# First head's row-maximum jobs in PSUM banks of their own, the second head's transposes set between them, queries loaded first, unread transposes on TensorE

**Trace summary.** The page is one execution under the profiler, slowest core; times in us unless marked ns, Lnnn a source line. Parts: engine busy times, 40 slices in busy tenths (PEclk is TensorE's granted clock), DMA queues, the critical chain, the costliest instruction groups (busy, mean ns, idle before and its releaser), DMA issues.

```text
span 754.8 us, 16897 instructions
## 1 busy us (share of the span) xinstructions
PE 730.2 (97%) x6404; PEld 545.3 (72%) x6404; DVE 480.5 (64%) x764; ACT 395.4 (52%) x784; POOL 477.2 (63%) x399
## 2 busy tenths in 40 slices
PE   4999999999999999999999999999999999999996
PEld 2777777776777777777777776533778888888885
DVE  7677676776776776767768746523895455454541
ACT  1566565664665655646656543313755454545452
POOL 1578878788788787887887873211784444444442
PEclk9999999999999999999999999999999999999999
DMA  3233334424425334344343208899401010101011
GB/s 101 67 91 80 104 104 135 121 90 135 118 89 149 106 105 147 93 137 117 99 133 113 79 26 311 314 388 367 162 1 43 0 43 0 42 0 42 1 42 43
DMA packets 51621, 81.82 MB, mean 108 GB/s; under 512 B 14556, under 2 KB 20572, under 8 KB 51548
## 3 DMA queue, kind: packets, MB, share of 16 engines
q1 hardware_dynamic: 51548, 80.83, 34.8%
HBM read 75.94 MB, written 4.79 MB: 107 GB/s over the span
## 4 chain that ended last, share of the span: by engine, by line
PE 86%; POOL 5%; DVE 4%; issue 2%; ACT 1%; DMA 1%; SPq 0%; POOLq 0%; DVEq 0%; ACTq 0%
PE ps L644 17%; PE ps L621 8%; PE ps L934 8%; PE ps L933 8%; PE ps L932 8%; PE ps L589 6%; PE ps L623 5%; PE ps L625 5%; PE ps L627 5%; POOL p_sum L483 4%; PE ps L655 3%; PE ps L554 2%; PE ps L820 2%; PE ps L922 2%; PE ps L846 2%
## 5 line engine op out<-in xcount | busy, mean ns | idle before, releaser
L483 POOL TENSOR_TENSOR p_sum<-p_sum,probs 128x576 f32<-128x576 f32 x158 | 234.7, 1485 | 23.2 <-ACT probs L1003 0.9
L1268 DVE TENSOR_REDUCE mx<-ps 128x2 f32<-128x1024 f32 (+1 forms) x160 | 189.4, 1218 | 81.7 <-PE ps L589 79.7
L1003 ACT ACTIVATE probs<-ps 128x576 f32<-128x576 f32 x288 | 183.8, 652 | 39.9 <-PE ps L627 26.0
L522 POOL TENSOR_TENSOR g_lo<-g_buf,g_hi 128x384 fp32r<-128x384 f32 x96 | 102.1, 1066 | 99.1 <-ACT g_hi L1164 99.1
L644 PE MATMUL ps<-probs,v_sb 128*64 128x288 f32 x1152 | 146.8, 409 | 0.1
L644 PEld LDWEIGHTS ps<-probs,v_sb 128*64 128x64 f32 x1152 | 79.9, 137 | 56.1 <-issue 5.2
L1497 DVE SCALAR_TENSOR_TENSOR v_buf<-u_buf 128x384 f32<-128x384 f32 x96 | 60.8, 634 | 87.3 <-ACT u_buf L1157 86.3
L932 PE MATMUL ps<-wo_hi,g_hi 128*128 128x512 f32 x288 | 112.9, 392 | 1.1 <-POOL g_lo L522 1.1
L934 PE MATMUL ps<-wo_lo,g_hi 128*128 128x512 f32 x288 | 113.1, 393 | 0.0
L933 PE MATMUL ps<-wo_hi,g_lo 128*128 128x512 f32 x288 | 112.9, 392 | 0.0
L1157 ACT ACTIVATE u_buf<-ps,half 128x384 f32<-128x384 f32 x96 | 55.6, 580 | 93.5 <-PE ps L922 93.5
(11 more groups left out here) (204 smaller groups left out, 1087.8 us busy)
## 6 DMA issues: line engine op xcount, KB each, us to landing
pre<-in_moe_w SPq DMA_DIRECT2D x41, 512.0 KB, 4.7
k_raw<-in_k SPq DMA_DIRECT2D x32, 288.0 KB, 3.9
v_sb<-in_v SPq DMA_DIRECT2D x32, 288.0 KB, 3.4
q_raw<-in_q SPq DMA_DIRECT2D x32, 256.0 KB, 2.6
from_x<-in_moe_w SPq DMA_DIRECT2D x9, 512.0 KB, 5.4
out<-o_stage SPq DMA_DIRECT2D x36, 128.0 KB, 2.3
p_inv<-inv_dram SPq DMA_DIRECT2D x62, 72.0 KB, 2.6
staged<-in_moe_w SPq DMA_DIRECT2D x8, 512.0 KB, 8.3
```

Source lines behind the costliest of these rows:

```text
L483: nc.gpsimd.tensor_tensor(total, total, probs[:, u, :], ALU.add).then_inc(probs_added, 1)
L1003: nc.scalar.activation(dst, ps[:, b0:b0 + 2, 0:HALF], ACT.Exp, scale=SCORE_SCALE).then_inc(exp_done, 1)
L1268: top = nc.vector.tensor_reduce(mx[0:w, NC * t:NC * t + 2], ps[0:w, b:b + 2, :], AX.X, ALU.max)
```

**Timings so far.**

| what | value |
|---|---|
| median of three runs | 756.68 us (756.43 to 756.69) |
| profiled execution, its time / its span | 756.79 us / 754.8 us |
| TensorE matmuls busy | 730.2 us, 97% |
| VectorE, ScalarE, GpSimd busy | 64%, 52%, 63% |
| TensorE matmuls busy in 0 to 25 us, by fives | 0.83, 2.06, 3.43, 3.23, 3.17 us |
| TensorE matmuls busy in 25 to 50 us | all 25 us |
| granted clock in each of these stretches | 1.00 |

**Computes.**

```python
def _attn_ref(q, k, v):                       # (4, 8, 1152, 64) each
    q_pool = q.reshape(B, H, S // 2, 2, D).mean(axis=3)
    scores = scale * np.matmul(q_pool, k.transpose(0, 1, 3, 2))
    scores = scores - np.max(scores, axis=-1, keepdims=True)
    attn = np.exp(scores)
    attn = attn / (np.sum(attn, axis=-1, keepdims=True) + 1e-09)
    return np.matmul(attn, v)
# then moe: softmax(x @ phi) over tokens and slots, 8 experts of w1, relu, w2; then g(h @ w_in) @ w_out
```

**Change tried.**

`load_q(0)` is issued ahead of `load_k(0)`. For head 0 the maximum jobs write banks 2 and 3, and 4 and 5, in turn, and wait for the rounded parts and no longer for the low parts; the end-of-sequence transposes of heads 0 and 1 go to banks 1 and 0, and head 0's turned maxima to bank 4. Head 1 is turned in two parts between head 0's maximum jobs; its low parts are formed in another order (the ends before, the main parts after head 0's maxima are placed), and head 0's first score step stands ahead of head 1's first maximum job. `warm(count, bank)` puts transposes of the identity on TensorE, 36 in all, whose results nothing reads. The rounding and low functions are split so that they can be called in parts; in the loop their order is as before.

```diff
--- before.py
+++ after.py
@@ -202,7 +202,9 @@
         def rows_of(g):
             return slice(D * g, D * g + D)
 
-        def job_bank(j):
+        def job_bank(m, j):
+            if m == 0:
+                return 2 if j % 2 == 0 else 4
             return 6 if j % 2 == 0 else 4
 
         def step_bank(n, s):
@@ -211,10 +213,12 @@
             return 2 * ((n + s) % 2)
 
         def tail_bank(m):
-            return 2 * (m % 2) + 1 if m < 2 else 2 * ((m + 1) % 2) + 1
+            if m < 2:
+                return 1 - m
+            return 2 * ((m + 1) % 2) + 1
 
         def neg_bank(m):
-            return 2 * (m % 2)
+            return 4 if m == 0 else 2 * (m % 2)
 
         def q_cols(t):
             return (t * P, P) if t < QT - 1 else (t * P, QLAST)
@@ -346,8 +350,8 @@
                     sp.dma_start(p_inv[D * h:D * h + D, :],
                                  inv_dram[:, HALF * h:HALF * h + HALF].to_broadcast([D, HALF])).then_inc(inverses_back, 16)
 
+            load_q(0)
             load_k(0)
-            load_q(0)
             load_k(1)
             load_q(1)
             load_v(0)
@@ -546,7 +550,9 @@
 
             def turn(m, j):
 
-                if m > 0:
+                if m == 1:
+                    pe.wait_ge(max_free, 1)
+                elif m > 1:
                     pe.wait_ge(max_free, JOBS * m - 1)
                 if j == 0:
                     pe.wait_ge(k_loaded, 32 * m + 32)
@@ -567,8 +573,11 @@
 
             def row_max(m, j):
 
+                if m == 0 and j in (0, QF):
+                    pe.wait_ge(rounded, 2 if j == 0 else ROUNDS)
                 if j == 0:
-                    pe.wait_ge(turn_free, 2 * m + 2)
+                    if m > 0:
+                        pe.wait_ge(turn_free, 2 * m + 2)
                 elif j == 1:
                     if m > 1:
                         pe.wait_ge(x_read, m - 1)
@@ -577,16 +586,17 @@
                 else:
                     pe.wait_ge(max_free, JOBS * m + (j - 1))
                 if j == QF:
+                    b = job_bank(m, j)
                     for t in (0, 2, 1, 3):
                         g = t // 2
-                        pe.matmul(ps[:, 6 + g, P * (t % 2):P * (t % 2) + P], q_hi[m % 2][rows_of(g), P * t:P * t + P],
+                        pe.matmul(ps[:, b + g, P * (t % 2):P * (t % 2) + P], q_hi[m % 2][rows_of(g), P * t:P * t + P],
                                   k_hi[m % 2][rows_of(g), KP:KP + P], start=True, stop=True)
-                    mm = pe.matmul(ps[:, 6, 2 * P:3 * P], q_hi[m % 2][rows_of(0), P * QF:P * QT],
+                    mm = pe.matmul(ps[:, b, 2 * P:3 * P], q_hi[m % 2][rows_of(0), P * QF:P * QT],
                                    k_hi[m % 2][rows_of(0), KP:KP + P], start=True, stop=True)
                 else:
                     t = min(j, QF)
                     for g in range(2):
-                        mm = pe.matmul(ps[:, job_bank(j) + g, :], q_hi[m % 2][rows_of(g), P * t:P * t + P],
+                        mm = pe.matmul(ps[:, job_bank(m, j) + g, :], q_hi[m % 2][rows_of(g), P * t:P * t + P],
                                        k_hi[m % 2][rows_of(g), 0:KP], start=True, stop=True)
                 mm.then_inc(max_full, 1)
 
@@ -603,8 +613,8 @@
                     pe.wait_ge(neg_free, n + 1)
                     if n > 0:
                         pe.wait_ge(turn_free, 2 * min(n + 2, HEADS))
-                if n == 0 and s == 1:
-                    pe.wait_ge(turn_free, 4)
+                if n == 0 and s == 0:
+                    pe.wait_ge(turn_free, 3)
                 if n == HEADS - 1 and s >= 2:
                     pe.wait_ge(exp_done, NT * n + max(s - 2, 0))
                 elif NT * n + s >= 2:
@@ -686,20 +696,36 @@
                               x_t[:, PAIRS * b + t, P * (QT - 1):SQ], start=(t == 0), stop=(t == KD - 1))
 
             pe.wait_ge(ident_ready, 2)
+
+            def warm(count, bank):
+                for _ in range(count):
+                    pe.transpose(ps[:, bank, 0:P], ident[:], ident[:])
+
+            warm(14, 0)
             turn(0, 0)
+            warm(3, 0)
             turn(0, 1)
-            for j in range(JOBS):
-                row_max(0, j)
+            warm(5, 0)
+            row_max(0, 0)
+            row_max(0, 1)
+            warm(6, 0)
+            row_max(0, 2)
+            turn(1, 0)
+            row_max(0, 3)
+            turn(1, 1)
+            row_max(0, 4)
+            row_max(0, 5)
             turn_neg_max(0)
-            turn(1, 0)
-            turn(1, 1)
+            warm(8, 5)
             pe.wait_ge(consts_ready, 1)
             pe.wait_ge(zeroed, 1)
             for n in range(HEADS):
                 for s in range(NT):
-                    if n + 1 < HEADS and s in JOB_STEPS:
+                    if n + 1 < HEADS and s in JOB_STEPS and (n > 0 or s > 0):
                         row_max(n + 1, JOB_STEPS.index(s))
                     scores(n, s)
+                    if n == 0 and s == 0:
+                        row_max(1, 0)
                     if n == HEADS - 1 and s == 3:
                         pe.wait_ge(phi_loaded, 16)
                         logits(0, range(0, KD // 2))
@@ -1016,10 +1042,12 @@
             def high(dst, src):
                 nc.scalar.activation(dst, src, ACT.Copy).then_inc(rounded, 1)
 
-            def round_k_q(m):
+            def round_k(m):
+                act.wait_ge(turned, 2 * m + 1)
+                high(k_hi[m % 2][:, 0:KP], ps[:, 6, :])
+
+            def round_q(m):
                 kh, qh, b = k_hi[m % 2], q_hi[m % 2], tail_bank(m)
-                act.wait_ge(turned, 2 * m + 1)
-                high(kh[:, 0:KP], ps[:, 6, :])
                 act.wait_ge(turned, 2 * m + 2)
                 high(qh[:, 0:P * QF], ps[:, 7, :])
                 high(kh[:, KP:KP + P], ps[:, b, 0:P])
@@ -1030,15 +1058,18 @@
                 nc.scalar.activation(q_pool[:, :, 1, :], q_pool[:, :, 0, :], ACT.Copy).then_inc(q_doubled, 1)
 
             double_q(0)
-            round_k_q(0)
+            round_k(0)
+            round_q(0)
             double_q(1)
-            round_k_q(1)
+            round_k(1)
+            round_q(1)
             double_q(2)
             for n in range(HEADS):
                 for s in range(NT):
                     exp_step(n, s)
                 if n + 2 < HEADS:
-                    round_k_q(n + 2)
+                    round_k(n + 2)
+                    round_q(n + 2)
                 if n + 3 < HEADS:
                     double_q(n + 3)
                 if n + 1 < HEADS:
@@ -1246,24 +1277,29 @@
             def low(dst, src, hi):
                 return nc.vector.tensor_tensor(dst, src, hi.bitcast(F32), ALU.subtract)
 
-            def low_k_q(m):
-                kh, kl, qh, ql, b = k_hi[m % 2], k_lo[m % 2], q_hi[m % 2], q_lo[m % 2], tail_bank(m)
+            def low_k(m):
                 dve.wait_ge(rounded, ROUNDS * m + 1)
-                low(kl[:, 0:KP], ps[:, 6, :], kh[:, 0:KP]).then_inc(turn_free, 1)
+                low(k_lo[m % 2][:, 0:KP], ps[:, 6, :], k_hi[m % 2][:, 0:KP]).then_inc(turn_free, 1)
+
+            def low_q(m):
                 dve.wait_ge(rounded, ROUNDS * m + 2)
-                low(ql[:, 0:P * QF], ps[:, 7, :], qh[:, 0:P * QF])
+                low(q_lo[m % 2][:, 0:P * QF], ps[:, 7, :], q_hi[m % 2][:, 0:P * QF])
+
+            def low_ends(m):
+                b = tail_bank(m)
                 dve.wait_ge(rounded, ROUNDS * m + ROUNDS)
-                low(kl[:, KP:KP + P], ps[:, b, 0:P], kh[:, KP:KP + P])
-                low(ql[:, P * QF:SQ], ps[:, b, P:P + QLAST], qh[:, P * QF:SQ]).then_inc(turn_free, 1)
+                low(k_lo[m % 2][:, KP:KP + P], ps[:, b, 0:P], k_hi[m % 2][:, KP:KP + P])
+                low(q_lo[m % 2][:, P * QF:SQ], ps[:, b, P:P + QLAST], q_hi[m % 2][:, P * QF:SQ]).then_inc(turn_free, 1)
 
             def top_of_rows(m, j):
                 dve.wait_ge(max_full, JOBS * m + j + 1)
                 if j == QF:
+                    b = job_bank(m, j)
                     nc.vector.tensor_reduce(mx[:, 0:QF * NC].rearrange("p (g i c) -> p g i c", g=2, i=2)[:, :, :, NC - 1],
-                                            ps[:, 6:8, 0:2 * P].rearrange("p g (i k) -> p g i k", i=2), AX.X, ALU.max)
-                    top = nc.vector.tensor_reduce(mx[0:QLAST, QT * NC - 1:QT * NC], ps[0:QLAST, 6, 2 * P:3 * P], AX.X, ALU.max)
+                                            ps[:, b:b + 2, 0:2 * P].rearrange("p g (i k) -> p g i k", i=2), AX.X, ALU.max)
+                    top = nc.vector.tensor_reduce(mx[0:QLAST, QT * NC - 1:QT * NC], ps[0:QLAST, b, 2 * P:3 * P], AX.X, ALU.max)
                 else:
-                    t, b = min(j, QF), job_bank(j)
+                    t, b = min(j, QF), job_bank(m, j)
                     w = q_cols(t)[1]
                     top = nc.vector.tensor_reduce(mx[0:w, NC * t:NC * t + 2], ps[0:w, b:b + 2, :], AX.X, ALU.max)
                 top.then_inc(max_free, 1)
@@ -1322,11 +1358,15 @@
```

(12 more changed lines are left out.)

**Estimate beforehand.** TensorE, busy for 97% of the span, was taken as the bound. An earlier start (3.3), the score step moved ahead (0.9) and the clock (1.2), less a 0.3 wait, made 5.1 us: 751.6 us, range 749.6 to 754.0.

**Outcome.** New time over old: 0.9971, so close to no change.

The changed kernel takes 753.96 us (median of 14 runs, 753.16 to 755.29) against 756.45 us before (14 runs, 755.58 to 756.94). The ratio is 0.9971 with a 95% interval of 0.9963 to 0.9979: faster by 0.29%, or 2.2 us (2.5 us between the two medians), where 5.1 us had been forecast. 753.96 us is just under the upper end of the stated range, 754.0 us.

The account below looks back on a forecast made before the run.

Parts of the forecast that it names:

- The bound: Whole kernel: TensorE is busy for 97% of the span, so an earlier start of its steady work moves the end equally.
- Starting the maxima ahead of the low parts: Head 0's start: with banks of their own, VectorE's maxima start near 8.7 us, not 10.58, and the join ends near 15.7.
- The wait for head 1's queries: Start, head 1's queries: a wait on them takes 0.3 us off the gain.
- way to the other side: Head 0's maxima: head 1's late transfers and slow transposes ahead of the fifth job stall them, giving 758.5 us; slower: chance 0.02.
- The clock: Start until about 26.1 us: unread transposes keep TensorE at the higher level; up to 2 us come back, 1.2 counted.
- The step from the join to head 1's first job: Behind head 0's join: head 1's turn and rounding vanish; from the join near 15.7 us to the job near 18.7.
- The term for the loop's first head: From head 1's first maximum job to head 0's weighing: 0.9 us from the moved score step plus 1.2 from TensorE's clock.
- the score step moved ahead: Head 0's first score step, 0.96 us before, already lies ahead of head 1's first maximum job; counted as 0.9 us.
- The sum: Whole kernel: 3.3 + 0.9 + 1.2, less 0.3, gives 5.1 us saved.
- 3.0 us up to head 1's first job: Start: head 1's first maximum job comes 3.3 us earlier, near 18.7 us, less 0.3 for a wait on head 1's queries.

**Why the prediction was right in direction and too large in size.**

**The bound was right.** TensorE is busy for over 99.7 of every 100 us from 100 to 400 us, so what the start saves is kept: head 0's weighing of the values (the products of its exponentials with the values) began 3.08 us earlier (29.10 against 32.18 us), the transfer behind the last score step was issued 3.15 us earlier, the span was 3.2 us shorter in the profiled executions. The median of 14 runs fell from 756.45 to 753.96 us, 2.5 us.

**Starting the maxima ahead of the low parts was right.** With banks of their own they were expected to start near 8.7 us instead of 10.58; they started at 8.44. That was partly luck: head 0's keys, now loaded behind the queries, landed 1.3 us later (5.5 against 4.17 us) and not 0.9 as assumed, and TensorE's higher clock level, which was to pay elsewhere, made up for it: the rounding ended at 7.81 us, and without any unread transpose it ended at 8.31.

**The wait for head 1's queries was the main step that failed.** The prediction said that the maxima's 7 us stay and the join ends near 15.7 us, and took off 0.3 us for a wait on head 1's queries, a size for which it gave no working. The wait was 1.76 us of idle VectorE and the join ended at 17.03 us. "Join" is the step in which VectorE brings the maxima of all jobs together. Head 1's query transposes now stand in TensorE's order ahead of head 0's fifth maximum job. Their load is issued behind head 1's keys at 8.05 us, lands at 11.8, and pooling (0.87) and doubling (0.48) bring it to 13.3 us. The transposes start at 13.45 and with the job take until 14.81, while VectorE had ended its fourth maximum at 13.04. The profile of the kernel before had the price: there the same load was issued at 8.88 us, pooled from 12.48 and doubled from 13.36 to 13.83 us, hidden only because head 1's queries were turned after 18 us:

```profile
8.88 0.43 SPq L325 DMA_DIRECT2D q_raw<-in_q  x1
...
12.48 0.86 POOL L455 TENSOR_TENSOR q_pool<-q_raw 128x320 f32<-128x320 f32 x1 [5.89 <-DMA q_raw<-in_q]
...
13.36 0.47 ACT L1030 ACTIVATE q_pool<-q_pool 128x320 f32<-128x320 f32 x1 [4.45 <-POOL q_pool L455]
```

With the queries loaded ahead of the keys the wait is gone, the join ends at 14.97 us, and the transfer behind the last score step was issued 2.6 us earlier than in the changed kernel (450.12 against 452.70 us). The prediction named this very stall as its way to the other side and still charged 0.3 us for it.

**The clock was the second.** The prediction counted 1.2 us for the unread transposes holding the high level. They did raise it earlier, as at 5.5 us four transposes took 0.66 us and in the kernel before 1.09 us, but they did not hold it. TensorE idled from 11.4 to 13.45 us for those same queries, the granted clock fell to 0.50 at 15.3 us, and then the last eight unread transposes ran at 0.21 us each and themselves held up the first score step, from 18.42 to 19.20 us. The step from the join to head 1's first job, expected at 3.0 us, took 3.30. With the queries loaded early the clock fell all the same, but stayed low only from 14.7 to 18.1 us. With more unread transposes in the two idle stretches, and the wait for the queries left as it was, the clock stayed at 1.00 and the kernel took 752.25 us, 1.7 us less than the changed kernel's 753.93 on the same chip. In the traces of these two the clock's share is smaller: 1.0 us from the join to head 0's weighing (11.06 against 12.07), 0.7 of it up to head 1's first job (2.63 against 3.30). The Trainium skill, "TensorE: Matmul & The Clock Gate", Part 1, "The HAM clock gate", states that the lower level is the default and that activity lifts it. The traces agree: the changed kernel's clock fell at 15.3 us behind idle time, and with that time filled it read 1.00.

**The term for the loop's first head was too large by a third.** Its two parts, the score step moved ahead (0.9) and the clock (1.2), make 2.1 us from head 1's first maximum job to head 0's weighing. Measured: 10.16 us before, 8.77 after, so 1.4 us, and 8.43 us with the clock at 1.00 throughout, so 1.7 us. VectorE limits that stretch, as the prediction allowed: before, it idled 1.12 us between head 1's first two maxima, and after, the maxima follow one another from 21.00 us on, so a faster TensorE has little left to give there. The kernel before, then the changed one:

```profile
25.20 3.55 DVE L1268 TENSOR_REDUCE mx<-ps 128x2 f32<-128x1024 f32 x3 [1.12 <-PE ps L589]
```

```profile
21.00 4.83 DVE L1304 TENSOR_REDUCE mx<-ps 128x2 f32<-128x1024 f32 x4 [1.38 <-PE ps L599]
```

**The sum.** The prediction's 3.0 us up to head 1's first job came out as 1.7 (22.02 to 20.33 us), its 2.1 us behind it as 1.4. The sum of 5.1 us was not out of reach of the start: with the queries early and the idle time filled, head 1's first job started at 17.93 us and the weighing at 26.37, 5.8 us earlier than before, and that profiled execution took 750.74 us. The median of five, 752.15 us, does not show it.

**The main cause** of the measured outcome: the change turns head 1 while head 0's maxima are taken, and that saves time behind the join. Of the 3.1 us by which head 0's weighing starts earlier, 0.5 lie ahead of the join (17.03 against 17.54 us), 1.2 between the join and head 1's first job, where the turn had stood (3.30 against 4.48 us), and 1.4 behind it. The earlier start of the maxima, 2.1 us, was almost all lost to the wait of 1.76 us for head 1's queries. Without any unread transpose the kernel took 754.96 us, a ratio of 0.9977 (0.9967 to 0.9986), although its join ended 1.0 us later than before; so the gain does not hang on the transposes. What the new banks, the new order and head 0's queries loaded first give singly was not run.

The rest of what was forecast was lost to head 1's late queries and to the lower level of the clock. In the traces the queries weigh more: against the changed kernel the transfer behind the last score step was issued 2.6 us earlier with the queries early, 1.2 us earlier with the idle time filled, and 2.8 us earlier with both. In the medians the two don't come apart: 752.95, 752.25 and 752.15 us against 753.96 and 753.93, with ratios of 0.9954 (0.9941 to 0.9968), 0.9947 (0.9934 to 0.9961) and 0.9946 (0.9933 to 0.9960). How the 1.8 us divide is open, and so is what keeps the medians above the traced executions. The start itself differs between executions: the maxima started at 8.2 to 8.4 us in five traces of kernels that begin alike and at 10.27 us in a sixth. That this is the reason is not shown.

**What to carry to other kernels.**

When work of the next stage is moved into the waits of this one, put each piece against the time at which its operands are ready, read from the chain of before: load, pooling and doubling ended at 13.8 us there, and TensorE, which reached the piece at 11.4 us, stood still until 13.45 with everything behind it. Filler for TensorE's clock paid here where it closed the idle stretches (752.25 against 753.93 us); at the lower level eight transposes took 1.91 us and not 1.04 and, put ahead of work that was due, delayed it. And read the time of the profiled execution next to the median: its marks explain that one execution only.

**What the hardware did that was not expected.**

- The granted clock fell to 0.50 during the second of two idle stretches of TensorE of only 2.05 and 2.04 us, with 1.6 us of work between them. With head 1's queries early it fell at 14.7 us, within an idle stretch of 1.64 us (13.38 to 15.02 us) and with none as long ahead of it from 5.3 us on. In the changed kernel the level then stayed low for 6.8 us, the last 5.0 of them with TensorE at work without a pause of more than 0.4 us.
- The granted clock reads 1.00 from the first microsecond, while transposes still take 0.21 us: 14 of them took 3.25 us from 1.53 us on, and four took 0.66 us at 5.53. In the kernel before it read 1.00 all through the start, while matmuls kept to the lower level until about 26.1 us. So in these traces the reading did not show the level before its first recorded fall, and durations had to. The Trainium skill, "TensorE: Matmul & The Clock Gate", "Seeing it yourself", warns that the clock's trace events have been seen to be unreliable.
- The level changes at other moments in other executions. With the last eight transposes left out, an edit that acts after 17 us, the first job's maxima started at 10.27 us instead of 8.44, since the keys' and queries' transposes still ran at the lower level after 5.4 us. There the unread transposes between them only took time: they took 0.84 and 1.27 us, and with no unread transposes at all the maxima started at 9.20 us. Four key transposes in that execution, where the changed kernel took 0.66 us:

```profile
5.40 1.11 PE L560 MATMUL ps<-ident,k_raw 128*128 128x128 f32 x4 [0.63 <-DMA k_raw<-in_k]
...
10.27 4.62 DVE L1303 TENSOR_REDUCE mx<-ps 128x2 f32<-128x1024 f32 x4 [0.48 <-PE ps L599]
```
